# The start of a two-MLP kernel: part of the first two convolutions moved to TensorE, and the weight splits re-ordered

## What was changed

Channels 128-191 of tiles 0 and 1 are no longer convolved by VectorE. GpSimd builds an identity, ScalarE multiplies it by the unnormalised taps into seven diagonal matrices, and TensorE multiplies them with shifted windows in float32, into PSUM banks that are not yet in use (256 columns a bank). Tile 1's window of these channels has a buffer and a load of its own. VectorE convolves channels 0-127 of tile 0 with the unnormalised taps; the softmax's division is applied when the result is split. Two matmuls on a zeroed tile stand ahead of all others. Group 0 of the first phase is finished before group 1. The pieces are numbered in another order. The low parts of the first three halves of weights move from GpSimd to VectorE; GpSimd makes each of the others only after a given ScalarE nonlinearity, and the wait ahead of TensorE's loop asks for all of them, as before (`w_split` now counts 29). TensorE waits for single halves of a piece instead of whole pieces.

```diff
+ORDER = [(0, 0), (0, 1), (1, 0), (0, 2), (1, 1), (0, 3), (1, 2), (1, 3)]
...
-            m, kind, k = n // (2 * PIECES), n % 2, n % (2 * PIECES) // 2
+            m = n // (2 * PIECES)
+            kind, k = ORDER[n % (2 * PIECES)]
             return m, kind, k, k % STAGES
+        def number(m, kind, k):
+            return 2 * PIECES * m + ORDER.index((kind, k))
+        def split(eng, n, half):
+            h = 2 * n + half
+            if h < 3:
+                eng.wait_ge(first_split, h + 1)
+            else:
+                eng.wait_ge(w_split, h - 2)
...
-            load_x(0, first=True)
-            for n in range(2 * STAGES):
-                load_piece(n)
-            load_x(1)
-            for n in range(2 * STAGES, 2 * PIECES + 4):
-                load_piece(n)
+            sp.dma_start(xwin_a[:, :], window(0)[0:DA, :]).then_inc(x0a_loaded, 16)
+            sp.dma_start(xwin_b[:, :], window(0)[DA:DA + 2 * DB, :]).then_inc(x0b_loaded, 16)
+            load_piece(0)
+            sp.dma_start(xnext_b[:, :], window(1)[DA:DA + 2 * DB, :]).then_inc(x1b_loaded, 16)
+            load_piece(1)
+            load_piece(2)
+            load_piece(4)
+            sp.wait_ge(tap_done, TAPS)
+            sp.dma_start(xwin_a[:, :], window(1)[0:DA, :]).then_inc(x_loaded, 16)
+            load_piece(3)
+            load_piece(5)
+            load_piece(6)
+            load_piece(7)
+            load_piece(8)
+            load_piece(9)
+            sp.wait_ge(conv_b_done, 1)
             load_x(2)
-            for n in range(2 * PIECES + 4, ALL_PIECES):
+            for n in range(10, ALL_PIECES):
                 load_piece(n)
             load_x(3)
...
+            nc.gpsimd.memset(ident[:, :, :], 0.0).then_inc(ident_set, 1)
+            for c in range(2):
+                pool.wait_ge(ident_set, c + 1)
+                nc.gpsimd.affine_select(out=ident[:, :, :], in_=ident[:, :, :], pattern=[[0, 2], [-1, DB]],
+                                        compare_op=ALU.not_equal, fill=1.0, base=-c * DB,
+                                        channel_multiplier=1).then_inc(ident_set, 1)
+            together = [0, 0, 0, 0, 1, 1, 1, 2, 3, 3, 4, 4, 5, 5, 6, 7]
+            for n in range(1, ALL_PIECES):
                 piece_loaded(pool, n)
                 for half, (raw, hi, lo) in enumerate(piece_views(n)):
-                    pool.wait_ge(w_hi, 2 * n + half + 1)
+                    h = 2 * n + half
+                    if h < 3:
+                        continue
+                    pool.wait_ge(w_hi, h + 1)
+                    pool.wait_ge(act_done, (together[h] if h < 16 else h - 8) + 1)
                     nc.gpsimd.tensor_tensor(lo, raw, hi.bitcast(F32), ALU.subtract).then_inc(w_split, 1)
...
+            act.wait_ge(tap_exp, 1)
+            act.wait_ge(ident_set, 3)
+            for k in range(TAPS):
+                nc.scalar.mul(diag[:, k, :], ident[:, :, :].rearrange("p c d -> p (c d)"),
+                              taps[:, 1, k:k + 1]).then_inc(diag_ready, 1)
             high_weights(0)
+            act.wait_ge(tap_chain, 6)
+            act.wait_ge(conv_b_done, 1)
+            halves = h_ps[1][:, :].rearrange("p (c t) -> p c t", c=2)[:, :, 0:HALF]
+            nc.scalar.mul(in_hi_b[1][:, :].rearrange("p (c t) -> p c t", c=2), halves,
+                          tap_stat[:, 1, 2:3]).then_inc(conv_hi, 1)
+            act.wait_ge(tap_done, TAPS)
+            nc.scalar.mul(in_hi_a[1][:, :], conv_a[:, :], tap_stat[:, 0, 2:3]).then_inc(conv_hi, 1)
             high_weights(1)
-            act.wait_ge(tap_done, TAPS)
-            nc.scalar.copy(in_hi_a[1][:, :], conv_a[:, :]).then_inc(conv_hi, 1)
             high_weights(2)
-            act.wait_ge(tap_done, 2 * TAPS)
-            nc.scalar.copy(in_hi_b[1][:, :], conv_b[:, :]).then_inc(conv_hi, 1)
+            act.wait_ge(conv_b_done, 2)
+            for c, bank in enumerate((acc_a[0], acc_b[0])):
+                nc.scalar.mul(in_hi_b[0][:, c * HALF:(c + 1) * HALF], bank[:, 0:HALF],
+                              tap_stat[:, 1, 2:3]).then_inc(conv_hi, 1)
             act.wait_ge(three_set, 1)
-            for g in range(GROUPS):
+            nonlinear(0, 0, 0)
+            nonlinear(0, 0, 1)
+            high_part(0, 0)
+            high_weights(3)
+            high_part(0, 1)
+            for g in range(2, GROUPS):
                 nonlinear(0, 0, g)
-                if g == TAPS - 1:
-                    split_conv(1, 0, False)
+                if g < 6:
+                    high_weights(g + 2)
+                if g == 6:
+                    act.wait_ge(tap_done, 2 * TAPS)
+                    nc.scalar.copy(in_hi_a[0][:, :], conv_a[:, :]).then_inc(conv_hi, 1)
                 high_part(0, g)
-                if g + 3 < 2 * PIECES:
-                    high_weights(g + 3)
...
+                    if kind == "first" and (g == 0 or g % 2 == 1):
+                        high_weights(2 * PIECES + (g + 1) // 2)
                     high_part(base, g)
-                    if kind == "first":
-                        high_weights(2 * PIECES + g)
...
+                    if kind == "first" and g in (1, 3, 5):
+                        high_weights(2 * PIECES + 5 + g // 2)
...
+            dve.wait_ge(x0a_loaded, 16)
+            tap(0, 0)
             nc.vector.tensor_reduce(tap_stat[:, :, 1:2], taps[:, :, :], AX.X, ALU.add).then_inc(tap_chain, 1)
+            dve.wait_ge(tap_done, 1)
+            tap(0, 1)
             dve.wait_ge(tap_chain, 4)
             nc.vector.tensor_scalar(tap_stat[:, :, 1:2], tap_stat[:, :, 1:2], 1e-9, None, ALU.add).then_inc(tap_chain, 1)
+            dve.wait_ge(tap_done, 2)
+            tap(0, 2)
             dve.wait_ge(tap_chain, 5)
             nc.vector.reciprocal(tap_stat[:, :, 2:3], tap_stat[:, :, 1:2]).then_inc(tap_chain, 1)
+            for k in range(3, TAPS):
+                dve.wait_ge(tap_done, k)
+                tap(0, k)
+            low_weights(0, 0)
             dve.wait_ge(tap_chain, 6)
+            dve.wait_ge(conv_hi, 2)
+            nc.vector.scalar_tensor_tensor(out=in_lo_a[1][:, :], in0=conv_a[:, :], scalar=tap_stat[:, 0, 2:3],
+                                           in1=in_hi_a[1][:, :].bitcast(F32), op0=ALU.mult,
+                                           op1=ALU.subtract).then_inc(in1_ready, 1)
+            halves = h_ps[1][:, :].rearrange("p (c t) -> p c t", c=2)[:, :, 0:HALF]
+            nc.vector.scalar_tensor_tensor(out=in_lo_b[1][:, :].rearrange("p (c t) -> p c t", c=2), in0=halves,
+                                           scalar=tap_stat[:, 1, 2:3],
+                                           in1=in_hi_b[1][:, :].bitcast(F32).rearrange("p (c t) -> p c t", c=2),
+                                           op0=ALU.mult, op1=ALU.subtract).then_inc(in1_ready, 1)
+            low_weights(0, 1)
+            low_weights(1, 0)
+            dve.wait_ge(diag_ready, TAPS)
             for part in range(2):
                 nc.vector.tensor_scalar(taps[:, part, :], taps[:, part, :], tap_stat[:, part, 2:3], None,
                                         ALU.mult).then_inc(tap_chain, 1)
+            dve.wait_ge(conv_hi, 4)
+            for c, bank in enumerate((acc_a[0], acc_b[0])):
+                cols = slice(c * HALF, (c + 1) * HALF)
+                nc.vector.scalar_tensor_tensor(out=in_lo_b[0][:, cols], in0=bank[:, 0:HALF],
+                                               scalar=tap_stat[:, 1, 2:3], in1=in_hi_b[0][:, cols].bitcast(F32),
+                                               op0=ALU.mult, op1=ALU.subtract).then_inc(in1_ready, 1)
             dve.wait_ge(tap_chain, 8)
-            dve.wait_ge(x_loaded, 32)
-            for part in range(2):
-                for k in range(TAPS):
-                    if k > 0:
-                        dve.wait_ge(tap_done, part * TAPS + k)
-                    tap(part, k)
-                    if part == 1 and k == 1:
-                        dve.wait_ge(conv_hi, 1)
-                        nc.vector.tensor_tensor(in_lo_a[1][:, :], conv_a[:, :], in_hi_a[1][:, :].bitcast(F32),
-                                                ALU.subtract).then_inc(in1_ready, 1)
-            dve.wait_ge(conv_hi, 2)
-            nc.vector.tensor_tensor(in_lo_b[1][:, :], conv_b[:, :], in_hi_b[1][:, :].bitcast(F32),
-                                    ALU.subtract).then_inc(in1_ready, 1)
-            for g in range(GROUPS):
+            nonlinear(0, 0, 0)
+            conv_tap_a(0)
+            nonlinear(0, 0, 1)
+            low_part(0, 0)
+            low_part(0, 1)
+            for g in range(2, GROUPS):
                 nonlinear(0, 0, g)
-                if g < TAPS - 1:
-                    conv_tap(1, g)
-                    if g == TAPS - 2:
-                        conv_tap(1, TAPS - 1)
-                if g == TAPS - 1:
-                    split_conv(1, 0)
+                if g in (2, 3):
+                    conv_tap_a(g - 1)
+                if g in (4, 5):
```

(152 more changed lines are left out.)

## The program it belongs to

```python
w = softmax(weight, axis=-1)                      # 8 heads x 7 taps (1e-9 added to the sum)
x_pad = concatenate([zeros((B, 6, D)), x], axis=1)
conv = einsum('hk,bskhg->bshg', w, windows(x_pad))  # causal depthwise convolution, 7 taps

h = conv.reshape(8192, 192) @ w_in1
y = (h * clip(h + 3, 0, 6) / 6) @ w_out1          # first MLP

h = y @ w_in2
g = where(h > 0, h, exp(min(h, 0)) - 1)
out = g @ w_out2                                  # second MLP
```

## Baseline

| | before |
|---|---|
| time, median of 3 runs | 1176.57 us (1176.09 to 1176.84) |
| profiled execution: time, span | 1176.34 us, 1174.5 us |
| TensorE matmul busy | 1144.5 us, 97% of the span |
| VectorE busy | 919.3 us, 78% |
| ScalarE busy | 628.6 us, 54% |
| GpSimd busy | 48.6 us, 4% (36 instructions) |
| granted TensorE clock | 1.00 |
| TensorE share of the chain that ended last | 94% |

### Profiler output for the unedited kernel

One profiled execution on the slowest core, in us unless ns is written; L12 is line 12 of the kernel. 1 busy time (PEld: TensorE's weight loads), 2 busy tenths in 40 slices (PEclk: granted clock), 3 DMA queues, 4 the chain that ended last, 5 costly groups with the idle time before them and its releaser, 6 DMA issues.

```text
span 1174.5 us, 23913 instructions
## 1 busy us (share of the span) xinstructions
PE 1144.5 (97%) x9680; PEld 1007.3 (86%) x9680; DVE 919.3 (78%) x969; ACT 628.6 (54%) x674; POOL 48.6 (4%) x36
## 2 busy tenths in 40 slices
PE   3999999999999999999999999999999999999998
PEld 2777888888888888888888888888888888888887
DVE  7988787877878778787887878778787787876766
ACT  3665554555555555554655546555555555545544
POOL 3443000000000000000000000000000000000000
PEclk9999999999999999999999999999999999999999
DMA  4320010010000100000010100100000010000000
GB/s 147 96 64 19 1 32 1 0 31 0 31 0 0 31 0 31 0 16 16 0 31 0 31 0 0 31 0 31 0 0 31 0 31 0 9 5 5 11 2 27
DMA packets 14760, 22.48 MB, mean 19 GB/s; under 512 B 1424, under 2 KB 5520, under 8 KB 14736
## 3 DMA queue, kind: packets, MB, share of 16 engines
q1 hardware_dynamic: 14592, 22.12, 6.0%
q10 hardware_dynamic: 144, 0.01, 0.0%
HBM read 15.83 MB, written 6.29 MB: 19 GB/s over the span
## 4 chain that ended last, share of the span: by engine, by line
PE 94%; DVE 4%; ACT 1%; issue 1%; DMA 0%; ACTq 0%
PE h_ps L520 29%; PE acc_a L534 29%; PE acc_b L542 20%; PE h_ps L527 15%; DVE conv_a L360 1%; DVE hidden L407 1%; DVE conv_b L360 1%; DVE g_lo L416 1%; ACT hidden L277 0%; DMA taps<-tap_w 0%; DVE in_lo_a L448 0%; PE acc_a L582 0%; PE acc_b L591 0%; PE acc_a L590 0%; PE acc_a L583 0%
## 5 line engine op out<-in xcount | busy, mean ns | idle before, releaser
L287 ACT CAST g_hi<-hidden 128x1024 fp32r<-128x1024 f32 x256 | 269.1, 1051 | 371.6 <-DVE hidden L412 244.7
L416 DVE TENSOR_TENSOR g_lo<-hidden,g_hi 128x1024 fp32r<-128x1024 f32 x256 | 317.1, 1239 | 127.5 <-ACT g_hi L287 127.3
L520 PE MATMUL h_ps<-in_hi_a,win_hi_a 64*128 64x512 f32 x1012 | 398.6, 394 | 6.4 <-issue 1.7
L534 PE MATMUL acc_a<-g_hi,wout_hi_a 64*128 64x512 f32 x1012 | 398.6, 394 | 0.0
L534 PE MATMUL acc_a<-g_hi,wout_lo_a 64*128 64x512 f32 x1012 | 397.9, 393 | 0.0
L520 PE MATMUL h_ps<-in_lo_a,win_hi_a 64*128 64x512 f32 x1012 | 397.9, 393 | 0.0
L520 PE MATMUL h_ps<-in_hi_a,win_lo_a 64*128 64x512 f32 x1012 | 397.8, 393 | 0.0
L534 PE MATMUL acc_a<-g_lo,wout_hi_a 64*128 64x512 f32 x1012 | 317.5, 393 | 0.0
L542 PE MATMUL acc_b<-g_hi,wout_b 64*128 64x512 f32 x1012 | 317.5, 393 | 0.0
L542 PE MATMUL acc_b<-g_lo,wout_b 64*128 64x512 f32 x1012 | 317.5, 393 | 0.0
L407 DVE SCALAR_TENSOR_TENSOR hidden<-hidden,h_ps 128x1024 f32<-128x1024 f32 x128 | 156.2, 1220 | 81.0 <-ACT hidden L277 80.8
(11 more groups left out here) (66 smaller groups left out, 1215.1 us busy)
## 6 DMA issues: line engine op xcount, KB each, us to landing
xwin_a<-x_win SPq DMA_DIRECT2D x16, 259.0 KB, 2.7
xwin_b<-x_win SPq DMA_DIRECT2D x16, 259.0 KB, 2.9
raw_in<-w_in SPq DMA_DIRECT2D x8, 512.0 KB, 4.8
out_t<-out_a SPq DMA_DIRECT2D x16, 256.0 KB, 2.9
raw_out<-w_out SPq DMA_DIRECT2D x8, 384.0 KB, 3.3
out_t<-out_b SPq DMA_DIRECT2D x16, 128.0 KB, 2.3
taps<-tap_w ACTq DMA_DIRECT2D x1, 7.0 KB, 2.4
```

What stands on the lines that cost most here:

```text
L287: nc.scalar.copy(g_hi[:, g % PARTS, :], hidden[:, g % 2, :]).then_inc(hi_ready, 1)
L416: nc.vector.tensor_tensor(g_lo[:, g % PARTS, :], hidden[:, g % 2, :], g_hi[:, g % PARTS, :].bitcast(F32), ALU.subtract).then_inc(lo_ready, 1)
L520: return nc.tensor.matmul(bank(g, c), w[HALVES[r], columns(g, c)], x[HALVES[r], :], start=start, stop=c == 0 and r == 1 and term == 2)
L534: return nc.tensor.matmul(acc_a[acc][:, :], w[HALVES[r], g * CPG + c, :], x[HALVES[r], g % PARTS, c * TOK:(c + 1) * TOK], start=g == 0 and ...
```

## On the chip

Change in run time: -1.0%.

| | before | changed |
|---|---|---|
| time, median | 1176.57 us (1176.09 to 1176.84) | 1164.22 us (1163.14 to 1166.49) |
| ratio, 95% interval | | 0.9898 (0.9887 to 0.9910) |
| profiled execution: time, span | 1176.34, 1174.5 us | 1164.05, 1162.3 us |
| TensorE matmul busy | 1144.5 us, 97% | 1152.9 us, 99% |
| VectorE busy | 919.3 us | 901.3 us |

A forecast was written before the change was run, and what follows sets the result against it. TensorE, busy for 97% of the span, was taken as the bound, so only the start could give anything. The second phase 13.7 us earlier, less 2.1 us given back, made 11.6 us less: 1165.0 us, range 1161.5 to 1169.5.

The forecast's parts named there:

- a first nonlinearity near 13.3 us: Start: TensorE's convolution ends at 11 us, group 0 needs about 2 us more, so ScalarE's first nonlinearity starts 10 us earlier.
- a second phase near 41 us: End of first phase: five groups of 4.47 us end at 40.6 us, so the second phase starts 13.7 us earlier.
- The step that TensorE goes densely from the first mixed group on: First phase: first mixed group starts near 18.2 us, after one group of input product and a wait; groups then take 4.47 us.
- bounds of 10.5 and 16.5 us: End of TensorE's added convolution: 28 steps of 0.43 us from 4.5 us end at 16.5, half of that at 10.5; 11 taken.
- the forecast's slow case: TensorE's convolution: float32 matmuls unpaired, 0.85 us each, end near 28 us; time about 1181 us; slower given 0.03.
- three slow taps: VectorE at the start: taps that rose from 0.76 to 1.63 us beside GpSimd's splits go back to 0.76 us.
- dense after the first phase: Later phases: TensorE, busy 97% of the span at 4.47 us a group, has nothing to gain once phases are dense.
- the last term of the sum: Ahead of TensorE's loop: waiting for the last weight half gives back 2.1 us: nonlinearity 1.12, split 0.72, and hand-overs.

## Review

### Why the prediction was right

It gave 1165.0 us in a range of 1161.5 to 1169.5; the kernel took 1164.22 us, 12.35 less than before. The main cause is the start: with seven of tile 0's fourteen taps moved from VectorE to TensorE, its convolution and the first products are done earlier. TensorE's wait of 16.3 us for VectorE is gone, ScalarE's first nonlinearity starts at 13.73 us instead of 23.56, and by the tenth of the 256 the lead is 13.4 us. But the sum came out through two errors that nearly cancelled: 4.1 us were gained where nothing was forecast, and 4.9 us were given back where 2.1 were.

- **The start, right.** The forecast was a first nonlinearity near 13.3 us, 10 earlier, and a second phase near 41 us, 13.7 earlier; it started at 41.59, with 13.1 us of lead. The step that TensorE goes densely from the first mixed group on held (forecast 18.2 us, measured 18.80): afterwards groups follow each other every 4.45 us. Of the 3.5 us by which the lead grows from the first to the tenth nonlinearity, 2.6 fall between the first and the fourth, where the kernel before takes 4.19, 4.39 and 4.17 us and the changed one 2.43, 3.94 and 3.76.
- **The price of the convolution on TensorE, right with some luck.** The forecast had bounds of 10.5 and 16.5 us for its end and took 11, near the lower one, without a row for the price; it ended at about 11.1. A pair of float32 matmuls of 256 columns takes 0.43 us at 2.4 GHz (two starts 0.21 us apart) and twice that at 1.2 GHz (with the first pairs at half clock, tile 0's seven took 6.17 us instead of 3.29), and the 64-row halves do run in pairs, so the forecast's slow case of 0.85 us for each matmul did not arise. That nearly all of it ran at 2.4 GHz was not certain: in another execution with the same start the full clock came at 7.40 us instead of 4.41, and the first nonlinearity at 15.17 us. The Trainium skill, "FP8 and Floating Point Precision", TensorE Precision Notes, gives "True FP32: 4 passes through PE array"; the trace agrees, since 4 x 256 columns at 2.4 GHz are 0.43 us.
- **What made the start earlier.** Read along VectorE, the taps of channels 0-127 are done at 9.19 us instead of 12.90: 1.0 us because the first begins earlier (3.97 instead of 4.99 us; the softmax's division no longer stands ahead of it), 2.7 us because three taps are not stretched. From there to the first nonlinearity it takes 4.5 us instead of 10.7; that stretch held the seven taps of channels 128-191, which ended at 21.05 us. In the changed kernel the chain up to the first nonlinearity lies on TensorE, not on these taps, so the shares of VectorE are not the shares of the gain. With channels 128-191 of tile 0 put back on VectorE the kernel took 1172.48 us, 8.3 more; in its profile the first nonlinearity came 8.9 us later, 3.96 us of it a wait of the test itself, and the taps stood on the chain. Without the two zero matmuls ahead of the convolution the kernel took 1166.18 us, 2.0 more, with overlapping ranges. Group 0 before group 1 was not tried by itself.
- **The taps and GpSimd, right in result, unproved in cause.** The forecast put three slow taps down to GpSimd's splits beside them; they had taken about 1.65 us and went to 0.78, as forecast. But with the first three weight splits put back on GpSimd they did not stretch (four taps in 3.12 us): the weights were late and the next operation was stretched, 1.81 us instead of 0.75. The kernel took 1165.86 us then, with a range that overlaps the changed kernel's, and the 0.70 us by which its profile starts later came from the load of tile 1's window.
- **The gain in the second and third phase, missing.** The forecast took TensorE, busy for 97% of the span, as dense after the first phase. It was not: between the 10th and 24th nonlinearity the kernel before took 66.41 us and the changed one 62.32. TensorE stood still there three times, 1.09, 0.58 and 1.67 us, waiting for `hidden`, because VectorE had no slack once its operations beside GpSimd's splits were stretched (the low part 2.3 us instead of 1.2). That GpSimd makes each split of the second MLP's weights only after a given nonlinearity, beside VectorE's read of PSUM, is not what cures it: taking this placing away changed nothing (first to last nonlinearity 1131.88 us either way, once the last split was not late). The schedule of ScalarE's high parts of the weights is a part of it: one piece in every group again, instead of every other group, cost 2.44 us. That test also moved the cast within the group, so rate and position are not told apart, and 1.7 us of the 4.1 stay open. The Trainium skill, "SBUF — State Buffer", Who interferes with whom, says that a VectorE instruction with two SBUF inputs contends with a GpSimd instruction that reads SBUF; the traces agree, since the low part and the taps stretch while the product that reads `h_ps` from PSUM takes 1.21 to 1.23 us throughout. An operation with one SBUF operand was stretched too, 1.23 us beside a split instead of 0.69, which that sentence does not cover.
- **What is given back, mis-sized.** The step that failed is the last term of the sum, 2.1 us for the split that waits for the third phase's last nonlinearity. The wait was forecast rightly and sized too small; for the clock behind it the sum had no term. TensorE stood still for 3.05 us: nonlinearity 1.03, split 1.17 (taken as 0.72; VectorE was at work beside it, which may be why), 0.65 us from the split's end to the first matmul, and 0.2 us of smaller steps. Then its clock fell: from 117.05 to 120.46 us it was granted half, 1.2 GHz, and matmul steps took 0.42 us, which cost 1.8 us more. With the last two splits one nonlinearity earlier both went and the kernel took 1160.36 us. The Trainium skill, "TensorE: Matmul & The Clock Gate", What's actually happening, says that the default state is throttled and activity releases the throttle; the trace agrees: half clock up to 4.41 us at the start and again behind the standstill, full clock again at 120.46 us, with the matmuls dense since 115.88.

### What to carry to other kernels

When a change moves weight preparation or any side work, follow its last piece to where the bounding engine waits for all of it: here one wait of 3.05 us ahead of a loop, with the slow clock behind it, took back 4.9 us of 17.5, and asking for the piece one step earlier returned 3.9 us. An engine that is busy for 97% of the span need not be dense in every phase: list its waits phase by phase (here 3.3 us in two phases that were taken as dense), and number the same operation in both traces and compare the starts. And spread side work until the neighbours it slows still fit in their cycle; where they fitted here, exact placing gained nothing.

### What was unexpected of the hardware

- A standstill of TensorE of 3.05 us was enough for half clock, and it came late: the matmuls resumed at 115.88 us, and the clock fell at 117.05 us, in the midst of dense work. Its cost varies: with channels 128-191 of tile 0 back on VectorE the same standstill, 3.06 us, had half clock from 125.93 us on, before the matmuls resumed at 126.70, and for 6.83 us instead of 3.41; the step between the two nonlinearities took 10.59 us instead of 9.41.
- The clock's rise at the start is not fixed. Four kernels with the same instructions up to there (the changed one, the one with the last two splits earlier, the one without the placing of the second MLP's splits, and the one with a piece in every group again) reached full clock at 4.41, 5.01, 7.40 and 5.53 us, with the first nonlinearity at 13.73, 14.03, 15.17 and 14.24 us. The start on TensorE, first of the changed kernel:

```profile
1.47 3.43 PE L785 MATMUL h_ps<-conv_b 128*128 128x512 f32 x4 [1.47 <-DVE conv_b L512]
4.83 3.29 PE L776 MATMUL h_ps<-xwin_b,diag 64*128 64x256 f32 x28
```

and of the kernel without the placing:

```profile
1.46 3.78 PE L786 MATMUL h_ps<-conv_b 128*128 128x512 f32 x4 [1.46 <-DVE conv_b L513]
5.18 4.37 PE L777 MATMUL h_ps<-xwin_b,diag 64*128 64x256 f32 x28
```

The same 14 matmuls take 3.29 or 4.37 us. The kernel's time now spreads over 3.35 us in four executions (1163.14 to 1166.49), where before it spread over 0.75; the three other kernels with this start spread over 1.0 to 1.5 us. That the clock's rise is the reason is likely, but only the profiled executions show it.
